# Building a small linear matrix from turned point weights instead of from products of two weight matrices

**Trace summary.** The page is one execution under the profiler, slowest core; times in us unless marked ns, Lnnn a source line. Parts: engine busy times, 40 slices in busy tenths (PEclk is TensorE's granted clock), DMA queues, the critical chain, the costliest instruction groups (busy, mean ns, idle before and its releaser), DMA issues.

```text
span 961.7 us, 14111 instructions
## 1 busy us (share of the span) xinstructions
PE 943.5 (98%) x4524; PEld 772.2 (80%) x4524; DVE 783.0 (81%) x784; ACT 792.4 (82%) x884; POOL 522.2 (54%) x276
## 2 busy tenths in 40 slices
PE   7999999999999999999999999999999999999996
PEld 5667888888888888888888888888888888888885
DVE  5787888888888788888888788888788888888775
ACT  4368888888888888888888888888888888888885
POOL 0546565555555555555555555555555555555564
PEclk9999999999999999999999999999999999999999
DMA  9300001001001001001001001001001001000000
GB/s 336 109 0 12 12 13 23 12 12 22 11 11 22 12 11 22 11 11 22 11 11 22 11 11 22 10 12 22 10 12 22 8 14 22 8 15 16 1 12 16
DMA packets 73835, 23.24 MB, mean 24 GB/s; under 512 B 58048, under 2 KB 69456, under 8 KB 73552
## 3 DMA queue, kind: packets, MB, share of 16 engines
q1 hardware_dynamic: 73728, 22.87, 9.4%
q10 hardware_dynamic: 80, 0.02, 0.0%
HBM read 10.61 MB, written 6.39 MB: 18 GB/s over the span
## 4 chain that ended last, share of the span: by engine, by line
PE 93%; DVE 3%; ACT 2%; issue 1%; POOL 1%; DMA 1%; SPq 0%; DVEq 0%; ACTq 0%
PE y_ps L409 18%; PE y_ps L404 18%; PE y_ps L405 18%; PE u_ps L404 9%; PE u_ps L409 9%; PE u_ps L405 9%; PE t_ps L579 9%; DVE relu_lo L924 1%; PE u_ps L434 1%; PE u_ps L422 1%; PE y_ps L480 1%; DMA x_nat<-in_x 1%; PE y_ps L599 1%; PE t_ps L422 0%; ACT angle L704 0%
## 5 line engine op out<-in xcount | busy, mean ns | idle before, releaser
L1062 POOL TENSOR_TENSOR gate_lo<-gate,gate_hi 128x1024 fp32r<-128x1024 f32 (+1 forms) x199 | 468.3, 2353 | 386.6 <-ACT gate_hi L730 386.6
L949 DVE SCALAR_TENSOR_TENSOR gate<-u_ps,angle 128x1024 f32<-128x1024 f32 (+1 forms) x197 | 237.9, 1208 | 84.5 <-ACT angle L704 84.4
L710 ACT ACTIVATE turns<-u_ps 128x1024 int32<-128x1024 f32 (+1 forms) x198 | 200.4, 1012 | 123.6 <-PE u_ps L409 122.3
L907 DVE SCALAR_TENSOR_TENSOR angle<-turns,u_ps 128x1024 f32<-128x1024 int32 (+1 forms) x198 | 236.9, 1196 | 62.5 <-ACT turns L710 60.5
L924 DVE SCALAR_TENSOR_TENSOR relu_lo<-t_ps,relu_hi 128x1024 fp32r<-128x1024 f32 (+1 forms) x195 | 231.8, 1189 | 1.8 <-ACT relu_hi L716 1.7
L704 ACT ACTIVATE angle<-angle 128x1024 f32<-128x1024 f32 (+1 forms) x200 | 207.4, 1037 | 1.0 <-DVE angle L907 0.8
L730 ACT ACTIVATE gate_hi<-gate 128x1024 fp32r<-128x1024 f32 (+1 forms) x199 | 207.0, 1040 | 1.2 <-DVE gate L949 1.1
L716 ACT ACTIVATE relu_hi<-t_ps 128x1024 fp32r<-128x1024 f32 (+1 forms) x195 | 194.6, 998 | 2.6 <-PE t_ps L579 2.5
L404 PE MATMUL y_ps<-relu_hi,wo_hi 128*128 128x512 f32 (+1 forms) x402 | 154.4, 385 | 0.0
L404 PE MATMUL y_ps<-gate_hi,wo_hi 128*128 128x512 f32 (+1 forms) x398 | 153.3, 386 | 0.9 <-DVE out_stage L897 0.9
L405 PE MATMUL y_ps<-relu_hi,wo_lo 128*128 128x512 f32 (+1 forms) x402 | 154.0, 384 | 0.0
(11 more groups left out here) (146 smaller groups left out, 762.4 us busy)
## 6 DMA issues: line engine op xcount, KB each, us to landing
out<-out_stage SPq DMA_DIRECT2D x96, 64.0 KB, 2.2
x_nat<-in_x SPq DMA_DIRECT2D x11, 512.0 KB, 8.7
a_t<-a_turned SPq DMA_DIRECT2D x352, 16.0 KB, 1.8
wi<-in_moe_w_in SPq DMA_DIRECT2D x2, 1024.0 KB, 14.7
x_nat<-in_x SPq DMA_DIRECT2D x2, 256.0 KB, 2.8
a_t<-a_turned SPq DMA_DIRECT2D x12, 8.0 KB, 1.8
x_nat<-in_x SPq DMA_DIRECT2D x1, 96.0 KB, 10.8
out<-out_stage SPq DMA_DIRECT2D x4, 24.0 KB, 1.9
```

Of the source, the lines that this page charges most:

```text
L710: act.activation(turns[:, c.ring, :, 0:c.width()], u_banks(c), ACT.Identity, bias=0.25).then_inc(turns_set, 1)
L907: dve.scalar_tensor_tensor(out=angle[:, c.ring, :, 0:wide], in0=turns[:, c.ring, :, 0:wide], scalar=0.25, in1=u_banks(c), op0=ALU.subtract ...
L949: dve.scalar_tensor_tensor(out=gate_of(e), in0=u_banks(e), scalar=TWO_PI, in1=angle[:, e.ring, :, 0:e.width()], op0=ALU.mult, op1=ALU.mult ...
L1062: pool.tensor_tensor(lo[:, 0:n], gate_of(g)[:, 0:n], hi[:, 0:n], ALU.subtract).then_inc(gate_lo_set, 1)
```

**Starting point.**

- median of 3 runs: 963.77 us
- profiled execution, its time: 963.45 us
- its span: 961.7 us
- TensorE (PE) busy: 943.5 us (98%)
- weight loads (PEld) busy: 772.2 us (80%)
- VectorE (DVE) busy: 783.0 us (81%)
- ScalarE (ACT) busy: 792.4 us (82%)
- GpSimd (POOL) busy: 522.2 us (54%)
- chain that ended last: PE 93%, DVE 3%, ACT 2%, issue 1%

**Computes.**

```python
def mab(q, kv):
    s = scale * (q @ kv.transpose(0, 2, 1))
    s = s - s.max(-1, keepdims=True)
    a = np.exp(s)
    a /= a.sum(-1, keepdims=True) + 1e-09
    return a @ kv
h = mab(I, x)                       # 32 x 128
x = mab(x, h)                       # 12480 x 128

h1 = x @ w_in                       # 128 x 2048
g = np.maximum(h1, 0.0) + alpha * np.minimum(h1, 0.0)
x = g @ w_out                       # 2048 x 128

h2 = x @ w_in2
out = (h2 * np.cos(h2)) @ w_out2
```

**Patch.** The turned blocks of w_in and the matrix w_in alpha w_out are not built any more. `turned_weights` multiplies each of the 16 blocks of w_in, as TensorE's weights, by the first 32 columns of `h_t`; `with_alpha` scales all 16 results by alpha in one VectorE instruction; `linear_parts` multiplies them by w_out in four column groups of 32, four blocks to a group; `linear_part` adds the four groups through `sel` and repeats the sum. The first two copies of turned attention weights (`head_copy`) go from VectorE to ScalarE.

```diff
@@ tensor, between the first maxima and h
-            w_in_transposes(0)
-            w_in_transposes(1)
             pe.wait_ge(max_set, 1)
             pe.transpose(y2_ps[0:1, 0:128], group_max[:], ident[:]).then_inc(max_tr, 1)
-            w_in_transposes(2)
...
-            w_in_transposes(3)
-            linear_gain(0, QB)
...
             pe.matmul(u_ps[:, 3, 0:M], ones[:], sel_sum[:], start=True, stop=True).then_inc(sum_mm, 1)
-            linear_gain(QB, QB + 2)
             pe.wait_ge(h_blocks_set, 1)
             pe.matmul(u_ps[:, 2, 0:M], h_blocks[:], sel[:, 0], start=True, stop=True).then_inc(h_mm, 1)
-            linear_gain(QB + 2, 2 * QB)
+
+            def turned_weights():
+                pe.wait_ge(wi1_in, 16)
+                for b in range(FB):
+                    mm = pe.matmul(y2_ps[:, M * b:M * (b + 1)], wi1[:, 128 * b:128 * (b + 1)], h_t[:, 0, :],
+                                   start=True, stop=True, skip_group_check=True)
+                mm.then_inc(hwt_mm, 1)
+
+            def linear_parts():
+                pe.wait_ge(wo1_in, 16)
+                pe.wait_ge(hw_alpha_set, 1)
+                for k in range(FB // G):
+                    for g in range(G):
+                        mm = pe.matmul(y2_ps[M * g:M * (g + 1), 0:C], hw_alpha[:, G * k + g, :], wo1[:, G * k + g, :],
+                                       start=(k == 0), stop=(k == FB // G - 1), skip_group_check=True)
+                mm.then_inc(part_mm, 1)
+
+            def linear_part():
+                pe.wait_ge(part_set, 1)
+                pe.matmul(y2_ps[:, 0:C], sel.rearrange("p r m -> p (r m)"), lin_part[:], start=True, stop=True
+                          ).then_inc(lin_mm, 1)
@@ tensor, before and in the steps
             transpose_a(0)
-            linear_gain(2 * QB, 3 * QB)
+            turned_weights()
...
-                if s == 0:
-                    linear_gain(3 * QB, FB)
                 if s in FILL and s != NP:
                     second_scores(FILL[s])
+                if s == 1:
+                    linear_parts()
@@ scalar
             for n in range(4):
                 point_weights_hi(n)
+            head_copy(0)
...
                     if s == 1:
-                        act.wait_ge(gain_mm, 5)
-                        act.copy(lin_gain[:], y2_ps[:, 0:C]).then_inc(gain_set, 1)
+                        act.wait_ge(part_mm, 1)
+                        act.copy(lin_part[:], y2_ps[:, 0:C]).then_inc(part_set, 1)
...
+                    if s == 5:
+                        head_copy(1)
@@ vector
-            with_alpha(0)
             for c in range(NC):
                 turn_exp(c)
...
-            for n in range(1, 4):
-                with_alpha(n)
...
+            def with_alpha():
+                dve.wait_ge(hwt_mm, 1)
+                dve.wait_ge(alpha_set, 1)
+                dve.tensor_tensor(hw_alpha[:], y2_ps.rearrange("p (b m) -> p b m", b=FB),
+                                  alpha_f[:].unsqueeze(2).to_broadcast([128, FB, M]), ALU.mult).then_inc(hw_alpha_set, 1)
...
             turn_scores(1)
-            head_copy(0)
...
                     if s == 0:
+                        with_alpha()
                         head_inverse(1)
...
-                    if s == 5:
-                        head_copy(1)
```

More of the change, by code:

```diff
@@ L87, in attention_and_two_ffns @@
         with ExitStack() as before_wi2_lo:
-            wi_alpha = sb("wi_alpha", [128, FB, C], F32, before_wi2_lo)
+            hw_alpha = sb("hw_alpha", [128, FB, M], F32, before_wi2_lo)
         wi2_lo = sb("wi2_lo", [128, FB, 128], F32R)
@@ L91, in attention_and_two_ffns @@
         lin = sb("lin", [128, C], F32R)
-        lin_gain = sb("lin_gain", [128, C])
+        lin_part = sb("lin_part", [128, C])
         scores = sb("scores", [TB, NB, M])
@@ L155, in attention_and_two_ffns @@
         h_mm, sum_mm, sum_step, h_ready = sem("h_mm"), sem("sum_mm"), sem("sum_step"), sem("h_ready")
-        wi_tr, wi_alpha_set, gain_mm, gain_set = sem("wi_tr"), sem("wi_alpha_set"), sem("gain_mm"), sem("gain_set")
+        hwt_mm, hw_alpha_set, part_mm, part_set = sem("hwt_mm"), sem("hw_alpha_set"), sem("part_mm"), sem("part_set")
         oma_set, wo1_set, wo1_hi_set, wo1_lo_set = sem("oma_set"), sem("wo1_set"), sem("wo1_hi_set"), sem("wo1_lo_set")
@@ L294, in xt_bank @@
             return (t_ps[:, 0], t_ps[:, 1], u_ps[:, 0], u_ps[:, 1])[t % 4]
-        def wi_bank(n):
-            return (u_ps[:, 0], u_ps[:, 1], t_ps[:, 0], t_ps[:, 1])[n]
         def s1_bank(c):
@@ L486, in _ @@
             pe.matmul(u_ps[:, 3, 0:M], ones[:], sel_sum[:], start=True, stop=True).then_inc(sum_mm, 1)
-            linear_gain(QB, QB + 2)
             pe.wait_ge(h_blocks_set, 1)
             pe.matmul(u_ps[:, 2, 0:M], h_blocks[:], sel[:, 0], start=True, stop=True).then_inc(h_mm, 1)
-            linear_gain(QB + 2, 2 * QB)
+            def turned_weights():
[16 more added lines that the diff above has]
+                          ).then_inc(lin_mm, 1)
             def point_weights(n):
-                pe.wait_ge(wi_alpha_set, 2)
+                if n == 0:
+                    pe.wait_ge(wi1_in, 16)
                 if n == 3:
@@ L510, in transpose_a @@
             def transpose_a(t):
-                if t == 0:
-                    pe.wait_ge(wi_alpha_set, 4)
                 pe.wait_ge(a_lo_set, t + 1)
@@ L517, in transpose_a @@
                 tr.then_inc(at_tr, 1)
[L519 to L522, removed]
             pe.wait_ge(h_ready, 1)
@@ L691, in _, with head_copy @@
             second_exp(0)
+            def head_copy(t):
+                act.wait_ge(at_tr, t + 1)
+                act.activation(a_t[:, t, :], at_bank(t), ACT.Copy).then_inc(at_sb, 1)
             for n in range(4):
                 point_weights_hi(n)
+            head_copy(0)
             act.wait_ge(wi2_in, 16)
@@ L793, in _ @@
             dve.tensor_scalar(neg_max[:], y2_ps[:, 128:129], -SCALE, None, ALU.mult).then_inc(neg_max_set, 1)
[L795 to L800, removed]
             def turn_exp(c):
@@ L862, in head_weights_0 @@
                                   a_split[:, :, :, 0, :], ALU.subtract).then_inc(a_lo_set, 1)
-            def head_copy(t):
-                dve.wait_ge(at_tr, t + 1)
-                dve.tensor_copy(a_t[:, t, :], at_bank(t)).then_inc(at_sb, 1)
+            def with_alpha():
[3 more added lines that the diff above has]
+                                  alpha_f[:].unsqueeze(2).to_broadcast([128, FB, M]), ALU.mult).then_inc(hw_alpha_set, 1)
             def point_weights_lo(n):
@@ L1017, in w_in2_lo @@
                 if n == 0:
-                    pool.wait_ge(gain_mm, 5)
+                    pool.wait_ge(part_mm, 1)
                 q = slice(QB * n, QB * (n + 1))
```

**Forecast.** TensorE runs almost gapless behind the first 70 us, so delays there reach the end whole. Early `h_t`, added work and waits made TensorE some 1.7 us late by step three; a shorter relu_lo wait left about 1.1: 964.9 us, range 963.2 to 966.4.

**Effect.** New time over old: 1.0038, so close to no change.

The changed kernel took 967.58 us (median of 6 runs, 966.69 to 970.00) where the kernel before took 963.72 us (median of 6, 963.55 to 964.42): a ratio of 1.0038 with a 95% interval of 1.0028 to 1.0049. It is slower by 3.9 us. The profiled execution took 967.51 us.

What follows compares the result with a forecast made beforehand.

Steps and rivals of the forecast that it cites:

- two waits of the old trace: TensorE's waits of 0.73 us before the second scores and 0.86 us for relu_lo, expected to absorb added work.
- The transposes of w_in filled waiting time and give back next to nothing: Ahead of `h_t`: these transposes ran while TensorE waited for the maxima, so removing them gains next to nothing.
- h_t comes 0.5 us earlier: Ahead of `h_t`: sums start some 0.4 us earlier and a gain portion goes, bringing `h_t` about 0.5 us earlier.
- The added TensorE work nets 2.5 to 2.8 us: Behind `h_t`: turned_weights 3.6 to 3.9 us plus linear_parts about 1.0, less some 2.1 for two gain portions.
- The estimate of 3.6 to 3.9 us for the 32 passes: Behind `h_t`: turned_weights' 32 full 128x128 block loads, estimated from eight such loads taking 0.97 us.
- The two portions that went: Two gain portions removed from TensorE, put at some 2.1 us by the first portion's 1.13 us.
- A wait of 0.73 us hides a part: TensorE's wait before the second scores at 45.55 us hides added work; second step's first product about 1 us later from `h_t`.
- The wait of TensorE for this scaling: `linear_parts` waits for the new `with_alpha`, queued behind relu_lo on VectorE, about 0.5 us.
- Taking the copy of 0.68 us off VectorE shortens the wait of 0.86 us for relu_lo: Later steps: the copy leaving VectorE shortens TensorE's 0.86 us wait for relu_lo at 65.92 us.
- Clearly slower, about 966.5 us: First steps: weight loads delay relu_lo, VectorE's queue carries all lateness; slower by over 0.2% given 0.21.

Runs made afterwards that it cites:

- the filler: Changed kernel plus the sixteen w_in transposes in their old places and twelve passes over w_in, all unread: 967.05 us, ratio 1.0026 to the kernel before.

**Why the prediction was wrong.**

The prediction was 964.9 us, a loss of about 1 us; the kernel took 967.58 us against 963.72 us, and 968.86 against 964.89 in a later pairing.

Two steps of the prediction failed. It counted a gain of 0.5 us ahead of `h_t`, where the traces show a loss of 0.5 to 2.5 us, because TensorE's clock fell. And of the work that it counted behind `h_t` it let two waits of the old trace take back about 1.4 us, where next to nothing came back.

The main cause is the run of 32 passes of the turned weights (16 products, two passes each), each with a full 128x128 weight load, between `h_t` and the first tile's first product: 3.66 us from the start of the first pass to the end of the last, where eight gain passes of 1.06 us stood before. The difference of 2.6 us is paid almost whole at the end. With twelve of the sixteen products left out, and the clock held up by useless passes around the maxima in both kernels compared, the kernel took 965.05 in place of 967.46 us. The second cause is TensorE's clock: the work that the change took away around the maxima had kept it at 2.4 GHz, and without it the sums over the points ran in part at 1.2 GHz and took 1.7 to 2.7 us longer.

Below, "the last first scores" are the last 14 passes ahead of the maxima, in front of all that was changed, and the pipeline is "settled" at the product of a_t and hw in the first step that runs as all later ones do.

- "The transposes of w_in filled waiting time and give back next to nothing", and "h_t comes 0.5 us earlier": this step failed, as it looked at time alone and not at the clock. TensorE worked 0.64 us of the 4 us around the maxima where it had worked 3.60 us, its granted clock fell from 1.00 to 0.50, and the 196 sums took 7.32 us, in a second trace 8.34 us, against 5.66 us at full clock. They started only 0.1 to 0.15 us earlier after the last first scores, not 0.4. h_t came 13.34 and 14.35 us after the last first scores, against 12.86 and 11.88 us in two traces of the kernel before. With useless transposes and passes put back in the old places the clock stayed at 1.00, the sums took 5.74 us and h_t came after 11.77 us. At full clock, then, the early h_t that I had counted is 0.1 us against the second trace of before, and 1.1 us against the first, whose sums had a pause of 0.78 us in them. The Trainium skill, page "TensorE: Matmul & The Clock Gate", section "What's actually happening", says that the slow clock is the default and that activity releases it; the fall after the idle stretch and its absence with the filler agree.
- "The added TensorE work nets 2.5 to 2.8 us": right in size. From h_t to the settled pipeline the changed kernel takes 43.25 to 43.37 us in five traces, the kernel before 40.53 and 40.54 us: 2.7 to 2.8 us. The estimate of 3.6 to 3.9 us for the 32 passes measured 3.66 us with the overlap of the first pass and the one before it, 3.49 us without, which is 0.109 us each, as much over 128 columns as over 32: the weight load sets the pace. The Trainium skill, page "TensorE: Matmul & The Clock Gate", section "LDWEIGHTS (loading the stationary operand)", gives P / 1.2 ns for P columns, by which an estimate for 128 columns is 107 ns; the trace's 0.109 us agrees. That the net came out is in part luck: the 24 passes more at that one place are 2.58 us by themselves, and the two other terms, 1.05 us of a second gain portion taken away and 1.08 us of `linear_parts` added, cancel. The two portions that went were put at 2.1 us from a first one of 1.13 us, which makes 2.26 us; in the old trace they took 1.06 and 1.05 us.
- "A wait of 0.73 us hides a part": this step failed too; it did not reach the end, since behind h_t the first steps hang on VectorE's queue. The first relu_lo starts 8.4 us after h_t in the kernel before and 10.6 us in the changed one, with VectorE idle for 3.1 us ahead of it. Behind it the scaling by alpha takes 0.68 us more, and the next turn of second scores starts 10.2 us after h_t before and 13.0 us after the change. From there the distance stays. Of the scaling little is left by itself: with only four of the sixteen blocks multiplied it runs all the same, and the settled pipeline is 0.14 us later than before, as moving the first a_t copy off VectorE lets relu_lo start after 8.05 us. The wait of TensorE for this scaling, put at about 0.5 us, measured 0.49 us with the clock held up.
- "Taking the copy of 0.68 us off VectorE shortens the wait of 0.86 us for relu_lo": that wait went, and nothing was won. In the next step relu_hi waits in ScalarE's queue behind an exponential; this waits for GpSimd's subtraction, and that for row maxima that VectorE computes ahead of the copy's old place. The chain that ended last passed by the copy. TensorE waited 0.48 us there instead.
- "Clearly slower, about 966.5 us, if the weight loads delay the first relu_lo so far that VectorE's queue carries the lateness and nothing is given back": this is what happened, and the fall of the clock came on top. I gave it too little weight, because I followed TensorE step by step and let the waits of the old trace absorb what they had absorbed there.
- The sum closes only roughly. Against the two traces of before, 2.7 to 2.8 us behind h_t and 0.5 to 2.5 us ahead of it make 3.3 to 5.2 us; the medians differ by 3.9 and 4.0 us. When the fall begins and ends against the sums varies from run to run (about 3.4 us in one trace, about 6.8 us in two others), and I did not try to pin it down.

One thing that looked like a cause is none: the clock also fell behind the turned weights in one trace of the changed kernel, for about 3.4 us. The time from h_t to the settled pipeline was 43.37 us with this fall and 43.25 to 43.27 us in four traces without it; the next turn of second scores on VectorE started 12.96 us after h_t with it, and 12.96 to 12.97 us without it.

**What to carry to other kernels.**

Work that only fills a wait on TensorE can be what keeps its clock at the upper level for the stage behind the wait; before taking it out, price that stage at half the clock too. When a product is made smaller by turning a matrix into the stationary side, count full weight loads and not columns. And a saving in an engine's queue reaches only what stands behind it there: follow the next wait to its source first.

**What the runs showed of the hardware that was not expected.**

- Passes with a 128x128 fp32 weight load took 3.66 us for 32, as the trace's rows have it, whether 32 or up to 128 columns followed each load.
- In all three traces in which the work around the maxima was missing, the granted clock fell to 0.50 in or behind that stretch, for about 3.4 us in one of them and 6.8 us in the two others, and the sums ran in part at this level.
- A stretch at half clock of about 3.4 us, in the first steps, cost 0.1 us at the end: VectorE's queue, by which the steps went there, kept its times (12.96 us from h_t to the next turn of second scores with the fall, 12.96 to 12.97 us in four traces without it).
